# Where TensorE's two paths stand in its code, and the order of the first three units of a banded attention

### Which function is being tuned?

```python
# q, k, v: 2 x 8 heads x 768 x 64; n_global = 8, n_local = 96
rel = pos[:, None] - pos[None, :]
is_global = pos[None, :] < n_global
is_local = (rel >= 0) & (rel < n_local)
dist = np.where(is_global & ~is_local, n_local, np.abs(rel))
s = scale * q @ k.T - slopes * dist
s = np.where(is_global | is_local, s, -1e9)
a = exp(s - max(s)); a = a / (sum(a) + 1e-9)
x = a @ v                                     # -> 2 x 768 x 512
u = x + (x.T @ U @ V).T                       # token mixing, rank 32
y = u + np.maximum(u @ w_ch1, 0) @ w_ch2      # channel layer, 512 -> 2048 -> 512
xk = mu_k * y + (1 - mu_k) * y_prev           # xr likewise with mu_r
k = np.maximum(xk @ w_k, 0)
out = sigmoid(xr @ w_r) * (k * k @ w_v)
```

### What was edited?

On TensorE the two branches change places: the general path comes first, under the inverted condition, and the banded attention second, so that its code is followed by that of the channel layer. The other engines' branches stay as they are. In TensorE's attention loop the scores of unit 3 are issued ahead of the turn of unit 1 instead of behind it. On ScalarE the copy of unit 0's turned weights is issued between the two exponentials of unit 1 instead of in iteration 2 (behind both).

```diff
@@ TensorE, banded_attention
                 for n in range(2, NU + 3):
+                    if n == UNITS:
+                        scores(n)
                     if n < NU + 2:
                         turn(n - 2)
                     if piece(n) and piece(n)[1] > 0:
                         mixing(*piece(n))
-                    if UNITS <= n < NU:
+                    if UNITS < n < NU:
                         scores(n)
                     if n >= 3:
                         weigh_rest(n - 3)
@@ TensorE
             fast = pe.value_load(banded[0:1, 0:1], min_val=0, max_val=1)
-            with pe.If(fast > 0):
-                banded_attention()
-            with pe.Else():
+
+            with pe.If(fast < 1):
                 pe.wait_ge(q_scaled, 2)
...
                 with pe.Fori(0, PAIRS - 1) as p:
                     dense_mixing(p)
+            with pe.Else():
+                banded_attention()
@@ ScalarE, banded_attention
                 for n in range(NU + 3):
-                    if 2 <= n < NU + 2:
+                    if 3 <= n < NU + 2:
                         evac(n - 2)
                     if piece(n) and piece(n)[1] > 0:
                         mixing(*piece(n))
                     if n < NU:
                         exps(n, 0)
+                    if n == 1:
+                        evac(0)
```

### What does the profiler show before the change?

One profiled execution on the slowest core, in us unless ns is written; L12 is line 12 of the kernel. 1 busy time (PEld: TensorE's weight loads), 2 busy tenths in 40 slices (PEclk: granted clock), 3 DMA queues, 4 the chain that ended last, 5 costly groups with the idle time before them and its releaser, 6 DMA issues.

```text
span 521.7 us, 9449 instructions
## 1 busy us (share of the span) xinstructions
PE 505.2 (97%) x3682; PEld 417.4 (80%) x3682; DVE 183.1 (35%) x477; ACT 131.8 (25%) x354; POOL 242.5 (46%) x234
## 2 busy tenths in 40 slices
PE   5999996999999999999999999999999999999997
PEld 4877785778888888888888888888888888888885
DVE  6777782121313313133131331312443233441323
ACT  5878882101110011100111001021321132203220
POOL 4046684066007200079700729990899579960000
PEclk9799998999999999999999999999999999999999
DMA  8878773004001200014400000000000200020002
GB/s 264 253 247 269 259 232 147 0 2 160 1 0 51 111 0 0 0 50 161 155 37 0 1 0 1 0 0 0 1 0 1 80 0 0 0 81 0 0 0 80
DMA packets 15343, 34.48 MB, mean 66 GB/s; under 512 B 1488, under 2 KB 1872, under 8 KB 15312
## 3 DMA queue, kind: packets, MB, share of 16 engines
q1 hardware_dynamic: 14448, 32.22, 18.4%
q10 hardware_dynamic: 864, 1.84, 1.0%
HBM read 30.91 MB, written 3.15 MB: 65 GB/s over the span
## 4 chain that ended last, share of the span: by engine, by line
PE 95%; issue 1%; DMA 1%; POOL 1%; ACT 1%; DVE 0%; ACTq 0%; POOLq 0%
PE psum L600 25%; PE psum L612 25%; PE psum L665 13%; PE psum L656 13%; PE psum L680 6%; PE psum L446 4%; PE psum L484 3%; PE psum L460 2%; PE psum L492 1%; PE psum L476 1%; PE psum L499 1%; DMA k_in<-in_k 1%; PE psum L507 1%; POOL dist L1091 0%; ACT probs L711 0%
## 5 line engine op out<-in xcount | busy, mean ns | idle before, releaser
L1012 DVE SCALAR_TENSOR_TENSOR HL<-psum,HH 128x512 fp32r<-128x512 f32 x48 | 33.2, 692 | 178.5 <-ACT HH L798 178.5
L798 ACT ACTIVATE HH<-psum 128x512 fp32r<-128x512 f32 x48 | 28.8, 600 | 235.7 <-PE psum L600 235.7
L600 PE MATMUL psum<-UH,w1h 128*128 (+1 forms) x192 | 75.8, 395 | 4.0 <-issue 4.0
L600 PE MATMUL psum<-UH,w1l 128*128 (+1 forms) x192 | 75.5, 393 | 0.0
L600 PE MATMUL psum<-UL,w1h 128*128 (+1 forms) x192 | 75.4, 393 | 0.0
L612 PE MATMUL psum<-HH,w2h 128*128 128x512 f32 x192 | 75.1, 391 | 0.0
L612 PE MATMUL psum<-HH,w2l 128*128 128x512 f32 x192 | 74.7, 389 | 0.0
L612 PE MATMUL psum<-HL,w2h 128*128 128x512 f32 x192 | 74.7, 389 | 0.0
L1139 POOL TENSOR_SCALAR w1h<-raw 128x2048 fp32r<-128x2048 f32 x4 | 7.7, 1916 | 118.3 <-PE psum L612 118.3
L1050 DVE TENSOR_TENSOR k_square<-k_relu 128x512 f32<-128x512 f32 x24 | 24.2, 1010 | 66.3 <-ACT k_relu L823 66.2
L600 PEld LDWEIGHTS psum<-UH,w1h 128*128 128x128 f32 x192 | 36.6, 191 | 11.7 <-issue 4.1
(11 more groups left out here) (121 smaller groups left out, 863.5 us busy)
## 6 DMA issues: line engine op xcount, KB each, us to landing
v_in<-in_v SPq DMA_DIRECT2D x16, 384.0 KB, 4.1
raw<-in_moe_w_ch SPq DMA_DIRECT2D x6, 1024.0 KB, 5.3
v_rest<-in_v_rest SPq DMA_DIRECT2D x8, 384.0 KB, 3.9
k_in<-in_k SPq DMA_DIRECT2D x6, 512.0 KB, 5.1
out<-result SPq DMA_DIRECT2D x12, 256.0 KB, 2.0
q_in<-in_q SPq DMA_DIRECT2D x6, 384.0 KB, 3.6
raw<-in_moe_w_ch SPq DMA_DIRECT2D x8, 256.0 KB, 4.0
raw<-in_moe_w_v SPq DMA_DIRECT2D x2, 1024.0 KB, 5.2
```

The lines of the kernel that those rows point to most:

```text
L600: mm = pe.matmul(bank[4 + f % 2][:, 0:BLK], w[:, kt, f * P:(f + 1) * P], x[:, kt, ds(blk * BLK, BLK)], start=kt == 0 and n == 0, stop=kt = ...
L798: act.activation(HH[:, f % 2, :], bank[4 + f % 2][:, 0:BLK], ACT.Relu).then_inc(hid_high, 1)
L1012: dve.scalar_tensor_tensor(out=HL[:, f % 2, :], in0=bank[4 + f % 2][:, 0:BLK], scalar=0.0, in1=HH[:, f % 2, :].bitcast(F32), op0=ALU.max, ...
```

### What were the times without the change?

| what | value |
|---|---|
| measured time, median of 3 runs | 522.59 us (520.54 to 523.24) |
| profiled execution: its own time | 523.73 us |
| profiled execution: its span | 521.7 us |
| TensorE busy | 505.2 us, 97% |
| VectorE, ScalarE, GpSimd busy | 183.1, 131.8, 242.5 us |
| chain that ended last | TensorE 95%, issue 1%, DMA 1% |
| granted TensorE clock, 10 to 12, 12 to 18, 18 to 20 us | 0.86, 0.50, 0.93 of full |
| granted TensorE clock, 84 to 86, 86 to 88, 88 to 92, 92 to 94 us | 1.00, 0.64, 0.50, 0.66 of full |
| share of the DMA engines, 6 to 8, 8 to 10, 10 to 12 us | 1.11, 0.88, 0.98 |
| share of the DMA engines, 84 to 86, 86 to 88 us | 0.96, 0.07 |

### What happened to the run time?

The edit saved 1.3% of the run time.

| | before | after |
|---|---|---|
| median | 521.98 us (20 runs) | 515.14 us (20 runs) |
| ratio, 95% interval | | 0.9869 (0.9847 to 0.9892) |
| profiled execution, its own time | 523.73 us | 514.89 us |
| profiled execution, span | 521.7 us | 513.0 us |
| TensorE busy | 505.2 us | 501.4 us |

The change took 6.8 us off, 1.3%. I had forecast 4.6 us off and a range from 516.0 us. The direction was right, and the gain was half as large again as forecast.

A forecast was written before the change was run, and what follows sets the result against it. The prediction took TensorE to set the end, with a code wait after the attention. From 522.6 us it took 5.9 (3.96 idle, 1.9 low clock) and added 1.3 at the start: 518.0 us, range 516.0 to 521.3.

The forecast's parts named there:

- What bounds the kernel at the end of the attention: Between attention and channel layer, TensorE idles 3.96 us, jumping over the general path and waiting for code not there.
- The gain, 5.9 us: At the channel layer's start, 3.96 us of idle time and about 1.9 us of low clock both go.
- The other engines' jumps are hidden: After the attention, ScalarE and VectorE still jump, but two tiles of hidden products, about 5.4 us, hide most of that.
- The loss at the start, 1.3 us: After unit 0's scores, a jump of about 3.9 us delays unit 1's scores to 10.4; net loss about 1.3 us.
- The reorderings: At the attention's start, copying earlier and scoring unit 3 ahead of the second turn take about 0.9 us off.
- The strongest way to the other side: At the start, the jump takes some 9 us, the clock falls early, attention starts over 6 us late: about 523.5 us.

### Why the gain was larger than forecast

The main cause of the measured 6.8 us is TensorE's code after the attention. Before, TensorE jumped there over the unused general path; the packet of instructions that it needed started 1.4 us after it had run dry, behind a load of weights, and TensorE stood still for 3.96 us. The clock then fell to its lower level, and the next 24 products took 7.86 us instead of 5.67. With the branches swapped and nothing else, both are gone and the kernel takes 516.05 us, a ratio of 0.9867 (0.9843 to 0.9892), which is the whole change's 0.9869.

- **What bounds the kernel at the end of the attention.** I read the 3.96 us of idle time without a releaser as missing code behind a jump. Right. An instruction packet starts inside the gap, and TensorE goes on 2.6 us after its start; with the general path cut short the gap vanished (517.0 us), and with the weight loads held back until later it shrank to 1.36 us (518.75 us).
- **The gain, 5.9 us.** Right in size: 3.96 of idle time and 2.19 of the low clock (I had 1.9) are 6.15 us, and the swap alone measured 7.0, with an interval from 5.6 to 8.2. The whole change's 6.8 us is 0.7 more than these 6.15, well within its interval (5.6 to 8.0).
- **The other engines' jumps are hidden.** Right: swapping their branches too gave 515.75 us, the same.
- **The loss at the start, 1.3 us.** This is the step that failed. I carried the 3.9 us over from the end of the attention to the start, let unit 1's scores begin near 10.4 us, which was to push the start back by about 2 us, and took 0.9 us back for the reorderings (2 less 0.9 is 1.1, not 1.3). The scores began at 7.1 us and no loss at the start can be seen. The jumps of these kernels had no price of their own that can be seen; the price was that of code that was not there. At the start TensorE stands still around the branch anyway (0.76 us in the kernel before, waiting for ScalarE's scaling of q), and the target, by an estimate about 0.6 of a packet of instructions away, was there in time. With the general path written out to 1,540 matmuls instead of 42, the scores did begin at 10.92 us and the kernel took 518.7 us, 2.5 to 3.6 us more than the changed one. Without this term my sum would have been 516.7 us. Of the 1.6 us that it would still lack, 0.6 is that I started from 522.6 us, the median of 3 runs, where 20 gave 521.98.
- **The reorderings.** I expected them to soften a late start. There was no late start, and by themselves they gave 521.59 us, a ratio of 0.9978 (0.9953 to 1.0002). They do bring the third turn of the attention forward, from 16.50 to 14.75 us, but on top of the swap their worth can't be measured.
- **The strongest way to the other side.** A jump of 9 us under full DMA did not come about even where the target was far, with the general path written out: TensorE stood 4.45 us there. The clock did fall early there, to 0.50 from 8 to 14 us, and the time was 518.7 us, not 523.5.

What stays open is why the code behind the same distance was there in time at the start and not at the end. At the end TensorE was using up code without a pause, while at the start it was waiting; the load of weights explains 2.6 of the 3.96 us. That TensorE's pause is the rest was not tried, and neither was the rival that it depends on where the branch and its target fall in their packets, which every edit of the code moves. Nor is it settled how much of the attention's scatter comes from late packets. It ended between 80.9 and 85.6 us in twelve profiles, that with the long path left out. The issue gaps between 17 us and its end add up to 1.8 to 4.9 us. The latest end has the most of them, but the earliest has 3.1 us, more than one with 1.9 us that ended at 83.2; so they are a part of the scatter at most.

### What carries over to other kernels?

Idle time of the bottleneck engine that no semaphore explains, next to a branch, can be code that has not arrived, as it was here: look for an instruction packet inside the gap and at what the DMA engines carried just before it. Put the path that is taken last, next to the code that follows it, and the unused one ahead, where the engine waits anyway; keep the unused one short (42 matmuls cost nothing that could be seen there, 1,540 cost 2.5 to 3.6 us). If that can't be done, hold large loads back over the jump: this alone gave 3.9 us, where the whole change gave 6.8. And before a stall is moved on paper from one place to another, ask what it was made of.

### What did the runs show of the hardware?

- From the start of an instruction packet (16 KB) to TensorE's going on it took 2.4 to 3.0 us in eight gaps of seven profiles. Of this the packet's own time on its DMA engine is 1.0 to 1.4 us; 1.4 to 1.6 us pass between its end and the next product.
- Late code also stops TensorE in straight code, with no jump near: 1.05 us at 35.3 us in the kernel before, 2.11 us at 19.1 us in the changed one, 2.56 us at 33.4 us with unit 3's scores moved alone. In the changed kernel's case the DMA engines were 91% busy.
- In the kernel before, the granted clock fell to the 1.2 GHz level (0.50) within the 3.96 us without a product, and 24 products at the start of the channel layer took 7.86 instead of 5.67 us; over 1.36 us without one it stayed at the 2.4 GHz level. Inside the attention two shorter gaps were followed by a low clock: 1.79 us with the general path cut short (0.50 from 46.7 to 50.0 us) and 2.56 us with unit 3's scores moved alone (0.50 from 37.2 to 40.5 us). One of 2.11 us in the changed kernel was not (1.00 from 19 to 26 us).
- A low clock in the first 20 us, in a stretch where TensorE waits for the other engines, cost nothing that can be seen: with five extra products, whose profile shows the full clock there, the time was 517.1 us, against 516.2 without them. With the low clock TensorE waited 0.36 us for the packet that starts near 18.9 us, with the full clock 2.11 and 2.13 us for packets that start at 18.8 and 18.6, and it went on at 20.9 to 21.2 us every time.
